# Third step of a blocked Fourier transform: one full-precision product against three products of high and low parts

## What was changed

Step 3's float32 product becomes three fp32r products: high table x high spectrum, high x low, low x high. The table's parts are made once (ScalarE high, GpSimd low). In every round ScalarE rounds `spec` to `spec_hi` (two copies), and `spec_lo = spec - spec_hi` is taken by VectorE for dp 0 and by GpSimd for dp 1. `spec` has one buffer in place of two, `spec_hi` and `spec_lo` one each. The ring for x has four buffers, and loads go one round earlier; step 1 of a round is split, its first group half a round ahead of the second. ScalarE's order follows, and the rounding of the first normalised tile moves from round 13's end to the middle of round 14.

```diff
@@ -46,7 +46,7 @@
 ALL = BATCH * CHUNKS
 GP = PAIRS // 2
 COLS = PAIRS * HALVES * NJ
-XRING = 3
+XRING = 4
 XROWS = 96
 BM = 2 * NM
 GROUPS, PACK = 4, 8
@@ -141,10 +141,13 @@
             + [OFF_R + RIGHTB + 6 * n * KB for n in range(2)])]
         tabs = at("tabs", [P, TB4], F32, OFF_Y + 21 * KB)
         w_fft = [at("w_b0", [P, HALVES, NJ, P], F32, OFF_G + 24 * KB), at("w_b1", [P, HALVES, NJ, P], F32, OFF_D + 18 * KB)]
-        x_ring = at("x_ring", [P, XRING, PAIRS, P], F32, OFF_R - 12 * KB)
-        u_ring = at("u_ring", [P, 2, 2, GP * HALVES, 2, NJ], F32, OFF_R)
+        x_ring = at("x_ring", [P, XRING, PAIRS, P], F32, OFF_X)
+        u_ring = at("u_ring", [P, 2, 2, GP * HALVES, 2, NJ], F32, OFF_R + 128)
         prod = at("prod", [P, 2, 2, COLS], F32, OFF_D + 7 * KB)
-        spec = at("spec", [P, 2, 2, COLS], F32, OFF_P)
+        spec = at("spec", [P, 2, COLS], F32, OFF_P)
+        spec_hi = at("spec_hi", [P, 2, COLS], F32R, OFF_P + 8 * COLS)
+        spec_lo = at("spec_lo", [P, 2, COLS], F32R, OFF_P + 16 * COLS)
+        tab3_hi, tab3_lo = at("tab3_hi", [P, P], F32R, OFF_Y + 8 * KB), at("tab3_lo", [P, P], F32R, OFF_Y + 8 * KB + 512)
         warm = at("warm", [P, 512], F32, OFF_A)
         z_ring = at("z_ring", [XROWS, 2, HALVES, GROUPS, P], F32, OFF_Z)
 
@@ -205,6 +208,8 @@
         f_in = [sem(f"f_in{n}") for n in range(CHUNKS)]
         f_signed = sem("f_signed")
         s1_mm, u_done, s2_mm, p_done, spec_done = (sem(n) for n in ("s1_mm", "u_done", "s2_mm", "p_done", "spec_done"))
+        spec_hi_done, spec_lo_done = sem("spec_hi_done"), [sem(f"spec_lo_done{dp}") for dp in range(2)]
+        tab3_hi_done, tab3_lo_done = sem("tab3_hi_done"), sem("tab3_lo_done")
         s3_mm, w_done = sem("s3_mm"), sem("w_done")
         w_stored = [[sem(f"w_stored{b}{half}") for half in range(HALVES)] for b in range(BATCH)]
         z_in = [[sem(f"z_in{par}{half}") for half in range(HALVES)] for par in range(2)]
@@ -284,7 +289,7 @@
 
                 if q >= XRING:
                     sp.wait_ge(s1_mm, 2 * (q - XRING) + 2)
-                sp.dma_start(x_ring[0:XROWS, XRING - 1 - q % XRING].rearrange("p i c -> p (i c)"), x[q]).then_inc(x_in[q % XRING], 16)
+                sp.dma_start(x_ring[0:XROWS, q % XRING].rearrange("p i c -> p (i c)"), x[q]).then_inc(x_in[q % XRING], 16)
 
             def load_f(n):
                 sp.dma_start(f_tiles[n][:].rearrange("p k c -> p (k c)"), filt[n]).then_inc(f_in[n], 16)
@@ -316,30 +321,30 @@
             load_x(2)
             load_f(1)
             load_f(2)
+            load_x(3)
             for q in range(3, 8):
-                load_x(q)
+                load_x(q + 1)
                 load_f(q)
-            load_x(8)
             load_x(9)
+            load_x(10)
             store_w(0, 0)
-            load_x(10)
+            load_x(11)
             sp.dma_start(consts[:], small).then_inc(consts_in, 16)
-            load_x(11)
+            load_x(12)
             sp.wait_ge(w_stored[0][0], 16)
             for t in range(2):
                 load_z(0, 0, t * GROUPS * XROWS, t)
             load_gv(0)
             store_w(0, 1)
-            load_x(12)
             load_x(13)
+            load_x(14)
             load_gv(1)
             sp.wait_ge(w_stored[0][1], 16)
             for t in range(2):
                 load_z(0, 1, t * GROUPS * XROWS, t)
-            load_x(14)
+            load_x(15)
             load_down(0)
             load_gv(2)
-            load_x(15)
             load_gv(3)
             for p in range(1, 4):
                 load_down(p)
@@ -458,7 +463,7 @@
                 if q:
                     pe.wait_ge(u_done, 2 * (q - 1) + g + 1)
                 for i in range(GP):
-                    mm = nc.tensor.matmul(bank[g][:, i * XROWS:(i + 1) * XROWS], x_ring[:, XRING - 1 - q % XRING, g * GP + i],
+                    mm = nc.tensor.matmul(bank[g][:, i * XROWS:(i + 1) * XROWS], x_ring[:, q % XRING, g * GP + i],
                                           tabs[:, 0:TB1], start=True, stop=True)
                 mm.then_inc(s1_mm, 1)
 
@@ -476,11 +481,13 @@
                 mm.then_inc(s2_mm, 1)
 
             def step3(q, dp):
-                pe.wait_ge(spec_done, 2 * q + dp + 1)
+                pe.wait_ge(spec_lo_done[dp], q + 1)
                 if q or dp:
                     pe.wait_ge(w_done, 2 * q + dp)
-                nc.tensor.matmul(bank[6][:, 0:COLS], tabs[:, TB3:TB4], spec[:, q % 2, dp],
-                                 start=True, stop=True).then_inc(s3_mm, 1)
+                else:
+                    pe.wait_ge(tab3_lo_done, 1)
+                split_product(bank[6][:, 0:COLS], tab3_hi[:], tab3_lo[:], spec_hi[:, dp], spec_lo[:, dp],
+                              True, True).then_inc(s3_mm, 1)
 
             def step4(u, half, b):
                 pe.wait_ge(z_in[u % 2][half], 16 * (u // 2 + 1))
@@ -547,22 +554,25 @@
             step2(1)
             step1(2, 0)
             step1(2, 1)
+            step2(2)
             step3(0, 0)
-            step2(2)
+            step1(3, 0)
             step3(0, 1)
-            step1(3, 0)
             step1(3, 1)
+            step1(4, 0)
             step3(1, 0)
-            step3(1, 1)
             for q in range(3, ALL - 1):
                 step2(q)
+                if q == 3:
+                    step3(1, 1)
                 if q == 10:
                     pe.wait_ge(consts_in, 16)
                 if q in S4_AT:
                     step4(*S4_AT[q][0], 7)
+                step1(q + 1, 1)
                 step3(q - 1, 0)
-                step1(q + 1, 0)
-                step1(q + 1, 1)
+                if q + 2 < ALL:
+                    step1(q + 2, 0)
                 step3(q - 1, 1)
                 if q in S4_AT:
                     step4(*S4_AT[q][1], 7)
@@ -684,6 +694,13 @@
                 nc.scalar.copy(w_fft[b][:, n, :, d0:d0 + PAIRS * HALVES],
                                bank[6][:, 0:COLS].rearrange("p (d j) -> p j d", j=NJ)).then_inc(w_done, 1)
 
+            def spec_high(q, dp):
+
+                a.wait_ge(spec_done, 2 * q + dp + 1)
+                if q:
+                    a.wait_ge(s3_mm, 2 * (q - 1) + dp + 1)
+                nc.scalar.copy(spec_hi[:, dp], spec[:, dp]).then_inc(spec_hi_done, 1)
+
             def copy_y(u, half, b):
 
                 order = S4_ORDER.index((u, half)) if u < 2 else 2 * u + half
@@ -781,27 +798,42 @@
             def xn_high(t):
                 a.wait_ge(xn_done, t + 1)
                 if t < 2:
-                    a.wait_ge(s1_mm, 2 * (ALL - 1 + t))
+                    a.wait_ge(s1_mm, 2 * ALL - (4, 0)[t])
                 else:
                     a.wait_ge(val_mm, 2 * PAIRS1 * (t - 1))
                 cols = slice(0, 2 * half2(t))
                 nc.scalar.copy(xn_hi[t % 2][:, :, cols], y[:, :, tile2_cols(t)]).then_inc(xh_done, 1)
 
-            for q in range(3):
+            for q in range(2):
                 u_out(q, 0)
                 u_out(q, 1)
+            a.wait_ge(tab2_in, 16)
+            nc.scalar.copy(tab3_hi[:], tabs[:, TB3:TB4]).then_inc(tab3_hi_done, 1)
+            u_out(2, 0)
+            spec_high(0, 0)
+            u_out(2, 1)
+            spec_high(0, 1)
             w_out_copy(0, 0)
+            u_out(3, 0)
             w_out_copy(0, 1)
-            u_out(3, 0)
+            spec_high(1, 0)
             u_out(3, 1)
+            u_out(4, 0)
+            spec_high(1, 1)
             w_out_copy(1, 0)
-            w_out_copy(1, 1)
             for q in range(3, ALL - 1):
-                w_out_copy(q - 1, 0)
+                spec_high(q - 1, 0)
+                if q == 3:
+                    w_out_copy(1, 1)
                 if q in S4_AT:
                     copy_y(*S4_AT[q][0], 7)
-                u_out(q + 1, 0)
+                spec_high(q - 1, 1)
                 u_out(q + 1, 1)
+                if q == 14:
+                    xn_high(0)
+                w_out_copy(q - 1, 0)
+                if q + 2 < ALL:
+                    u_out(q + 2, 0)
                 w_out_copy(q - 1, 1)
                 if q in S4_AT:
                     copy_y(*S4_AT[q][1], 7)
@@ -821,13 +853,16 @@
                     root(0)
                 elif q == 13:
                     nc.scalar.activation(spare[:, 1:2], ones[:, 0:1], ACT.Silu)
-                    xn_high(0)
             for i in range(4, 2 * PAIRS1):
                 w1_high(i)
+                if i in (4, 7):
+                    spec_high(ALL - 2, i // 7)
             w_out_copy(ALL - 2, 0)
             silu(0, 0)
+            spec_high(ALL - 1, 0)
             down_w_high(0)
             w_out_copy(ALL - 2, 1)
+            spec_high(ALL - 1, 1)
             silu(0, 1)
 
             def relu(t, p, e):
@@ -1019,6 +1054,11 @@
                                                op0=ALU.mult, op1=ALU.mult).then_inc(p_done, 1)
                 nc.vector.tensor_tensor(prod[NR:P, dp, 1], xs[0:NR, 0:COLS], fi, ALU.mult).then_inc(p_done, 1)
 
+            def spec_low(q):
+
```

(25 more changed lines are left out.)

## The program it belongs to

```python
def reference(x, filt_r, filt_i, w_gate, w_val, w_out, rms_g, w_in, w_out2, s, b):
    X = np.fft.rfft(x, axis=1)                       # x: (2, 3008, 256)
    y = np.fft.irfft(X * (filt_r + 1j * filt_i)[None], n=3008, axis=1)
    x = y.reshape(6016, 256)
    xn = x / np.sqrt(np.mean(x * x, -1, keepdims=True) + 1e-6) * rms_g
    g = xn @ w_gate                                  # 256 -> 1536
    x = (g / (1 + np.exp(-g)) * (xn @ w_val)) @ w_out
    r = np.maximum(x @ w_in, 0)                      # 256 -> 2048
    return (s * r * r + b) @ w_out2
```

## Where the time went without the edit

| what | value |
|---|---|
| measured time, median of 3 | 1189.66 us |
| profiled execution, its own time | 1188.75 us |
| its span | 1186.8 us |
| granted TensorE clock, share of full | 1.00 |
| busy in the span: PE / DVE / ACT / POOL | 1177.3 / 911.1 / 754.2 / 144.4 us |
| chain that ended last: PE / DVE | 95% / 4% |
| busy in the first 100 us: PE / DVE / ACT / POOL | 95.7 / 70.0 / 51.7 / 64.9 us |

### Its profile

The page is one execution under the profiler, slowest core; times in us unless marked ns, Lnnn a source line. Parts: engine busy times, 40 slices in busy tenths (PEclk is TensorE's granted clock), DMA queues, the critical chain, the costliest instruction groups (busy, mean ns, idle before and its releaser), DMA issues.

```text
span 1186.8 us, 19567 instructions
## 1 busy us (share of the span) xinstructions
PE 1177.3 (99%) x7111; PEld 1034.5 (87%) x7111; DVE 911.1 (77%) x1368; ACT 754.2 (64%) x1212; POOL 144.4 (12%) x157
## 2 busy tenths in 40 slices
PE   9999999999999999999999999999999999999998
PEld 6667888888888888888888889999999999999897
DVE  5779877777777777777777677787877778787786
ACT  3475554545546455464554377888787778778776
POOL 5476111111111111111000000000000000000000
PEclk9999999999999999999999999999999999999999
DMA  8772002111021110200002430000000000000000
GB/s 274 234 247 84 15 14 80 57 56 41 23 80 56 57 40 23 89 25 18 1 1 81 185 127 6 14 18 19 1 17 17 17 0 17 18 1 19 18 19 18
DMA packets 31375, 63.16 MB, mean 53 GB/s; under 512 B 2880, under 2 KB 18496, under 8 KB 30784
## 3 DMA queue, kind: packets, MB, share of 16 engines
q1 hardware_dynamic: 31296, 62.12, 15.3%
HBM read 38.12 MB, written 23.99 MB: 52 GB/s over the span
## 4 chain that ended last, share of the span: by engine, by line
PE 95%; DVE 4%; issue 1%; ACT 1%; DVEq 0%; ACTq 0%
PE bank L497 18%; PE bank L496 18%; PE bank L495 18%; PE bank L638 7%; PE bank L636 7%; PE bank L635 7%; PE bank L536 5%; PE bank L538 5%; PE bank L537 5%; PE bank L461 2%; PE bank L490 2%; PE bank L472 2%; PE bank L482 2%; DVE rt_lo L1090 1%; DVE right L1079 1%
## 5 line engine op out<-in xcount | busy, mean ns | idle before, releaser
L865 ACT CAST rt_hi<-right 128x750 fp32r<-128x750 f32 (+3 forms) x190 | 175.6, 929 | 84.7 <-DVE right L1154 64.8
L495 PE MATMUL bank<-xn_hi,gv_hi 128*128 128x500 f32 (+1 forms) x576 | 224.9, 390 | 2.1 <-ACT act L720 2.1
L496 PE MATMUL bank<-xn_lo,gv_hi 128*128 128x500 f32 (+1 forms) x576 | 224.7, 390 | 0.0
L497 PE MATMUL bank<-xn_hi,gv_lo 128*128 128x500 f32 (+1 forms) x576 | 224.3, 389 | 0.0
L1162 DVE TENSOR_TENSOR rt_lo<-right,rt_hi 128x750 fp32r<-128x750 f32 (+3 forms) x190 | 202.1, 1070 | 27.2 <-ACT rt_hi L865 25.8
L731 ACT CAST rt_hi<-right 128x750 fp32r<-128x750 f32 (+3 forms) x144 | 126.9, 926 | 130.4 <-PE bank L538 125.3
L1090 DVE TENSOR_TENSOR rt_lo<-right,rt_hi 128x750 fp32r<-128x750 f32 (+3 forms) x144 | 153.3, 1075 | 63.6 <-ACT rt_hi L731 63.5
L638 PE MATMUL bank<-rt_hi,out_both 128*128 128x250 f32 (+1 forms) x665 | 186.0, 280 | 0.0
L635 PE MATMUL bank<-rt_hi,out_both 128*128 128x250 f32 (+1 forms) x665 | 185.5, 279 | 0.0
L636 PE MATMUL bank<-rt_lo,out_both 128*128 128x250 f32 (+1 forms) x665 | 185.3, 279 | 0.0
L497 PE MATMUL bank<-xn_hi,in_both 128*128 128x500 f32 (+1 forms) x384 | 150.0, 391 | 0.0
(11 more groups left out here) (127 smaller groups left out, 1986.3 us busy)
## 6 DMA issues: line engine op xcount, KB each, us to landing
out_both<-wrec SPq DMA_DIRECT2D x8, 896.0 KB, 4.7
x_ring<-x SPq DMA_DIRECT2D x16, 384.0 KB, 4.6
by_j<-w_b SPq DMA_DIRECT2D x4, 1536.0 KB, 6.5
z_ring<-by_j SPq DMA_DIRECT2D x32, 192.0 KB, 3.0
out<-staged SPq DMA_DIRECT2D x20, 250.0 KB, 2.1
f<-filt SPq DMA_DIRECT2D x8, 576.0 KB, 7.1
in_both<-inrec SPq DMA_DIRECT2D x8, 512.0 KB, 3.7
wrec<-prep_hi SPq DMA_DIRECT2D x8, 448.0 KB, 2.7
```

What stands on the lines that cost most here:

```text
L495: nc.tensor.matmul(acc, hi, xh, start=first, stop=False)
L496: nc.tensor.matmul(acc, hi, xl, start=False, stop=False)
L497: return nc.tensor.matmul(acc, lo, xh, start=False, stop=final)
L865: nc.scalar.copy(rt_hi[p % 2][:, a0:a1, 0:h], right[p % 2][:, a0 + 1:a1 + 1, 0:h]).then_inc((rh1_done, rh2_done)[part], 1)
```

## Expected

The prediction took TensorE to set the pace in the middle rounds, with DVE and POOL nearly full at the end. 5 us gained less 2 us charged gave 3 us off, 1189.7 to 1186.5 us, range 1182.5 to 1190.5.

## Timing with the edit

Change in run time: +1.1%.

The changed kernel takes 1202.39 us (median of 4 runs, 1201.58 to 1203.25) against 1189.63 us for the kernel before; the ratio is 1.0108, with a 95% interval of 1.0091 to 1.0126. Forecast were 1186.5 us and a range up to 1190.5.

What follows compares the result with a forecast made beforehand.

Steps and rivals of the forecast that it cites:

- The gain in the middle: Rounds 2 to 11: step 3's three passes save about 0.25 us per product, 0.5 us a round, 5 us in all.
- The charge for the end: Last four or five rounds: added POOL and DVE work, partly hidden by PE, costs 2 us of new PE idle time.
- The way named for the other side: Spec's single-buffer chain paces rounds, DVE and POOL disturb each other at the end: middle gains 1, end loses 4, 1192.7 us.

## Looking back

### Why the prediction was wrong

**The main cause.** The kernel became 12.8 us slower because the subtractions for the low parts were put into the in-order queues of VectorE and GpSimd in rounds 11 to 15, beside the normalisation of the first token tile and the preparation of weights. With these ten subtractions left out, roundings and passes kept, the kernel took 1194.0 us in place of 1202.4; with GpSimd's five alone left out, 1198.4 us. The other parts: the new order, the lead and the fourth buffer alone cost 1.0 us (1190.1 us), and the three passes in rounds 0 to 10 about 3 us (1193.2 us with the late rounds as before, less the order's 1.0), most of it by round 4.

**The gain in the middle, forecast at 5 us.** The forecast was 0.25 us for each product, 0.5 us a round in ten rounds. It was mis-sized and then consumed. A float32 product's slot on TensorE of 0.75 us ahead of step 1 became 0.61, and that of 0.77 us ahead of step 2 became 0.70; I had expected 0.51, by the pace of a long row of passes, 0.22 us at 500 columns. But the first of the three passes takes 0.26 us, and the last 0.28 where step 2 follows. A round without a wait fell from 4.77 to 4.54 us, by 0.23 us. From step 2 of round 4 to that of round 12 that would be 1.8 us; measured were 41.7 us before and 41.5 after. The rest went to four late starts of step 3, each behind a low part, of 0.13, 0.34, 0.47 and 0.76 us (what these rounds last above 4.54 us); the first three parts came from GpSimd, the last from VectorE.

**The opening rounds.** I hadn't counted them. There GpSimd also turns the signs of the filter, and its order is sum, sum, sign, subtraction. From step 2 of round 2 to that of round 4 it took 11.07 us before, 11.73 with the new order alone and 14.23 with the change: 2.5 us by the three passes and what feeds them. TensorE waits there three times for a low part, 0.59 and 1.15 us for GpSimd's and 0.44 for VectorE's. No run left out the subtractions of these rounds alone.

**The charge for the end, forecast at 2 us.** This is the term that failed: it was near 9 us (1202.4 against 1193.2 us with the late rounds as before). I saw that VectorE was busy for 14.26 of 15 us and GpSimd for 13.10, and still took most of the added work as hidden behind TensorE's gate and value products: by my own terms, 1 us a round on GpSimd and 0.5 on VectorE, five rounds are 7.5 us, and I charged 2. Next to nothing was hidden. The ten subtractions, 0.56 and 1.0 us each where undisturbed, sum to 7.8 us and cost 8.4; that the two are near each other is no derivation, since they lie on two engines beside TensorE. Each operation is also a place where its engine stands still until the input has come. In the changed kernel VectorE waited 9.4 us and GpSimd 8.4 us between 60 and 118 us for ScalarE's rounding, which was behind the normalisation's square root, which had waited for VectorE; the products and sums of the next round stood behind them. Letting the late subtractions take a constant, without the wait for ScalarE, gave back 2.8 us (1199.6 us); moving ScalarE's roundings of one round ahead of the square root, about 2.1 us (1200.3 us). What is left of the 8.4, 5.6 us, is busy time and the wait that takes the first one's place, VectorE's for the sum on GpSimd (3.7 us). How these two share it wasn't measured.

**Full engines that disturb each other.** In the changed kernel a subtraction of 250 columns on VectorE took 2.21 us beside a GpSimd operation of 2.28 us; undisturbed it took 0.42 us before. It stood at the head of what PE's third idle stretch waited for (timeline after):

```profile
106.17 2.28 POOL L1374 TENSOR_TENSOR down_both<-down_w,down_both 128x896 fp32r<-128x896 f32 x1
...
106.52 2.21 DVE L1124 TENSOR_TENSOR right<-right 128x250 f32<-128x250 f32 x1
...
108.76 1.03 ACT L748 CAST rt_hi<-right 128x1000 fp32r<-128x1000 f32 x1 [3.35 <-DVE right L1124]
...
110.33 0.78 PE L502 MATMUL bank<-xn_hi,gv_hi 128*128 128x500 f32 x1 [2.41 <-ACT act L737]
```

The Trainium skill, page "SBUF — State Buffer", section "SBUF: two separate sides", says that VectorE with two inputs in SBUF and a GpSimd operation that reads SBUF exclude each other for a whole instruction. The rows above agree in the main: the short one ends 0.28 us after the long one, where 0.42 would be left if it had only begun then.

This meeting came with GpSimd's late subtractions. In the four kernels that kept them and step 3's passes (the change itself, the one with products of constants added on TensorE, the one with another order on ScalarE, the one whose late subtractions take a constant) a 250-column operation on VectorE takes 2.19 to 2.22 us near 105 us, and TensorE's longest wait for `act` is 2.4 to 2.8 us. In the kernel before and in those without GpSimd's late subtractions no such operation takes over 1.37 us and that wait is 1.0 us at most. Where GpSimd kept them and step 3 was a float32 product, both lie between, at 1.5 and 1.8 us. That fits the 4.0 us that GpSimd's five gave back; no run kept the subtractions and moved the meeting.

**The clock, not in the prediction.** TensorE's idle stretches of 3.5, 3.0 and 2.4 us were each followed by some us at half clock (0.86 of full on average from 70 to 118 us, 1.00 before). With products of constants in the first two stretches the clock stayed at 1.00 from 70 to 118 us, the third one included, and the time fell only to 1199.9 us: most of the low clock was hidden behind the engines that TensorE waited for.

**The way named for the other side.** It had the slower case at 1192.7 us, by a chain of sum, rounding, subtraction and product on a single buffer, and by VectorE and GpSimd disturbing each other. The second half was right in kind. The first wasn't, as far as TensorE and the single buffer go: with a float32 product that waits for the sum alone in the late rounds, from two buffers, and the added work kept, the kernel took 1202.0 us. The waits of sum, rounding and subtraction among the other engines were still in that run.

### What to carry to other kernels

A saving on the busiest engine is real only where the engines that pay for it have slack in that stretch. Where one is busy for 95% of it, take no part of an added operation as hidden, and remember that all that follows in its queue also waits for its input. Before trusting a hidden cost, follow the new operation's input back: here it came from an engine that itself waited for the payer. Do such a change first in the stage with slack alone, and test whether it gains there.

### What the runs showed of the hardware

- Three fp32r passes of 384 columns between float32 products took 0.61 us where a product with a 96-column moving tile followed and 0.70 where step 2 did, 0.26 for the first pass; one float32 product of the same shape took 0.75 and 0.77 us.
- VectorE's 384-column subtraction with both inputs in SBUF took 0.56 us alone and up to 1.36 us beside GpSimd's sum; the 250-column one 0.42 us alone and 2.21 beside a GpSimd operation of 2.28 us.
- Products of constants kept the granted clock at 1.00 where it had fallen to 0.50, and gave back 2.5 us of a loss of 12.8.
